# A block of the first expert's second 128 rows is computed ahead of the block list

## The edit

A block XB, the second 128 rows of the first expert, is done right behind block 0, ahead of the list. Its number stands as one more index, NB, of the tables; in all counts of semaphores it is the second block, and the blocks of the list are counted one further (`seq`). If the count of the first expert among the first 12 tiles is at least 256, the flag `whole` is 1; then the list has one block fewer (`cum` less `whole`), and its block 1 starts at the third 128 rows. If not, the list keeps all its blocks. The first expert's weights are loaded into set 1, which lies over the attention's x, and not into set 0 behind the first mixture's last uses; the second expert's go to set 0. The 24 matmuls on ones are gone. ScalarE takes over the copies from PSUM of the two blocks ahead (relu and high parts), VectorE does the low parts in the middle of the table. The row of chosen experts is compared against numbers in PSUM.

```diff
-    SPARE = NB - NT
+    NR = NT - 1
+    SPARE = NB - NR
...
+    def seq(b):
+        if isinstance(b, int):
+            return 1 if b == XB else b + (b > 0)
+        return b + 1
...
-    SPLITS = {2: [0], 3: [1, 2], 4: [3], 5: [4, 5], 6: [6], 7: [7], 8: []}
+    SPLITS = {1: [], 2: [3, 4], 3: [5], 4: [6], 5: [7], 6: [], 7: [], 8: []}
...
@@ SyncE @@
-            reload(E1, 0, v1, v2, e)
-            reload(E1, 1, v1, v2, e)
+            sp.wait_ge(sem("xg_ready"), LAST + 1)
+            load_w(1, v1, v2, e, 0)
+            load_w(1, v1, v2, e, 1)
             sp.wait_ge(sem("scattered"), 16 * TP)
             sp.dma_start(meta[:, 0, :], token_of[ds(e * N, P), :]).then_inc(meta_in[0], 16)
-            reload(E1, 2, v1, v2, e)
-            reload(E1, 3, v1, v2, e)
+            sp.dma_start(meta[:, XB, :], token_of[ds(e * N + P, P), :]).then_inc(meta_in[0], 16)
+            for c in range(2, NW):
+                load_w(1, v1, v2, e, c)
             e_next = expert(1)
             sp.wait_ge(sem("h_psum"), FT * (LAST + 1))
             for c in range(NW // 2):
-                load_w(1, v1, v2, e_next, c)
-            sp.wait_ge(rows_in[0], 16)
+                load_w(0, v1, v2, e_next, c)
+            sp.wait_ge(rows_in[0], 32)
             store_x(NG - 1, 0)
             store_x(NG - 1, 1)
             for c in range(NW // 2, NW - 1):
-                reload(E1, c, v1, v2, e)
+                reload(E1, c, v1, v2, e_next)
...
-                if n == 2:
-                    for c in range(NW // 2, NW):
-                        load_w(1, v1, v2, e_next, c)
@@ GpSimd @@
-            for c in range(NW // 2):
-                split_lo(0, (E1 - 1) * NW + c, c)
-            for t in range(TP, NT - 1):
-                scatter(t)
-            scatter(NT - 1)
-            for c in range(NW // 2, NW):
-                split_lo(0, (E1 - 1) * NW + c, c)
+            scatter(TP)
+            split_place(0, [0, 1])
+            scatter(TP + 1)
+            split_place(0, [2, 3])
+            scatter(TP + 2)
+            split_place(0, [4, 5])
+            scatter(TP + 3)
+            split_place(0, [6, 7])
+            scatter(NT - 2)
+            scatter(NT - 1)
+            split_place(1, [0, 1, 2])
@@ ScalarE @@
+            act.wait_ge(sem("xT_psum"), 2)
+            sc.activation(xThi_r[:, :, :], psum[:, XT_B, :].rearrange("x (r t) -> x r t", r=KT), ACT.Copy)\
+                .then_inc(sem("xThi_ready"), 1)
+            take_ahead_h(0, 0)
             gate_exp(NT - 1)
...
+            place1(0)
+            take_ahead_h(0, 1)
+            place1(1)
+            take_ahead_hThi(0, 0)
+            take_ahead_hThi(0, 1)
+            take_ahead_h(1, 0)
...
@@ VectorE @@
-                vec.tensor_copy(topf[:, :], logits[:, 0:1])
+                ids = psum[:, bank, 64:64 + E2]
+                vec.tensor_copy(ids, expert_id[:, :])
...
-                vec.tensor_scalar(chosen[:, :], expert_id[:, :], topf[:, 0:1], None, ALU.is_equal)\
-                    .then_inc(sem("chosen_ready"), 1)
+                vec.tensor_scalar(chosen[:, :], ids, topf[:, 0:1], None, ALU.is_equal).then_inc(sem("chosen_ready"), 1)
...
-                vec.tensor_tensor(chosen_sum[:, :], chosen_sum[:, :], chosen[:, :], ALU.add)\
+                again = psum[:, bank, 72:72 + E2]
+                then(vec.tensor_scalar(again, psum[:, bank, 64:64 + E2], topf[:, 0:1], None, ALU.is_equal),
+                     "again_ready", t + 1)
+                vec.tensor_tensor(chosen_sum[:, :], chosen_sum[:, :], again, ALU.add)\
...
+                vec.tensor_scalar(whole[:, :], rank_[:, 0:1], float(2 * P), None, ALU.is_ge)
...
             choose(NT - 1, 2, G_B[2])
+            dve.wait_ge(sem("xThi_ready"), 2)
+            vec.tensor_tensor(xTlo_r[:, :, :], psum[:, XT_B, :].rearrange("x (r t) -> x r t", r=KT), xThi[:, :, :],
+                              ALU.subtract).then_inc(sem("xT_ready"), 1)
             assign(NT - 1, G_B[2], last=True)
...
+            chain(vec.tensor_scalar(cum, cum, whole[:, 0:1], None, ALU.subtract))
...
+            take_ahead_hTlo(0, 0)
+            take_ahead_hTlo(0, 1)
+            chain(vec.scalar_tensor_tensor(sb, twice[:, :], 1.0, sb, ALU.is_equal, ALU.add))
...
-            take_h(0)
-            take_hT(0)
+            take_ahead_hTlo(1, 0)
+            take_result(0)
+            take_ahead_hTlo(1, 1)
             rows_arrive(1)
             take_rows(1)
...
@@ TensorE @@
             first_block(0, [2])
+            for kt in range(KT):
+                last = tr(psum[:, XT_B, kt * P:(kt + 1) * P], rows1[:, kt * P:(kt + 1) * P], ident[:, :])
+            last.then_inc(sem("xT_psum"), 1)
...
-            for _ in range(24):
-                mm(psum[:, HT_B, :], ones[:, :], ones[:, :].unsqueeze(1).to_broadcast([P, 4, P]), start=True, stop=True)
...
+            first_product(XB, [0])
+            transpose_h(0, first=True)
+            first_product(XB, [1])
+            second_product(0, range(0, 4))
+            transpose_h(XB)
+            second_product(0, range(4, FT))
+            second_product(XB, range(0, 4))
+            transpose_rows(1)
+            second_product(XB, range(4, 6))
             pe.wait_ge(sem("table_ready"), 1)
-            transpose_h(0, first=True)
-            second_product(0, range(0, 4))
-            transpose_rows(1)
-            second_product(0, range(4, 6))
             first_product(1)
             transpose_rows(2)
-            second_product(0, range(6, FT))
+            second_product(XB, range(6, FT))
             transpose_h(1)
```

More of the change, by code:

```diff
@@ L150, in chunked_attention_then_two_moes @@
     pair_f = pair[:, :, :].bitcast(F32)
-    meta = small("meta", [P, NB, 2], U32)
+    meta = small("meta", [P, NB + 1, 2], U32)
     meta_f = meta[:, :, :].bitcast(F32)
@@ L378, in _ @@
                     done = sp.value_load(tab[0:1, ds(TAB_CUM + e - 2, 1)], min_val=0, max_val=NB)
-                    through, split = sp.snap(done + 1), [sp.snap(NW * (E1 + e - 2) + NW // 2 * (i + 1)) for i in range(2)]
+                    through, split = sp.snap(done + 2), [sp.snap(NW * (E1 + e - 2) + NW // 2 * (i + 1)) for i in range(2)]
                     for i, products in enumerate(("l1b_psum", "l2_psum")):
@@ L446, in _, with split_place @@
                 scatter(t)
+            gp.memset(rows1[:, :], 0.0).then_inc(sem("rows1_zeroed"), 1)
             for i in range(TG):
                 pool.wait_ge(x_out[i], 16 * (NG - 2))
[L450 to L453, removed]
-            for c in range(NW // 2):
-                split_lo(0, (E1 - 1) * NW + c, c)
-            for t in range(TP, NT - 1):
-                scatter(t)
+            pool.wait_ge(meta_in[0], 32)
+            pool.wait_ge(sem("rows1_zeroed"), 1)
+            for b, to in ((0, rows0), (XB, rows1)):
+                gp.indirect_dma_start(to[:, :], None, x_rows[0:TP * P, :],
+                                      bass.IndirectOffsetOnAxis(ap=meta[:, b, 0:1], axis=0),
+                                      bounds_check=TP * P - 1, oob_is_err=False).then_inc(rows_in[0], 16)
+            def split_place(p, cs):
+                for c in cs:
+                    split_lo((p + 1) % 2, (E1 - 1 + p) * NW + c, c)
+            scatter(TP)
[7 more added lines that the diff above has]
+            scatter(NT - 2)
             scatter(NT - 1)
-            for c in range(NW // 2, NW):
-                split_lo(0, (E1 - 1) * NW + c, c)
+            split_place(1, [0, 1, 2])
             for i in range(TG):
@@ L466, in _ @@
                     gather(n, b)
-                if n >= 2:
-                    for c in SPLITS[n]:
-                        split_lo(1, E1 * NW + c, c)
+                split_place(1, SPLITS[n])
             def store_block(b):
-                pool.wait_ge(sem("row_done"), b + 1)
+                pool.wait_ge(sem("row_done"), seq(b) + 1)
                 gp.indirect_dma_start(out, bass.IndirectOffsetOnAxis(ap=meta[:, b, 0:1], axis=0),
-                                      rows[:, b, :], None, bounds_check=N - 1, oob_is_err=False)\
+                                      rows_x if b == XB else rows[:, b, :], None, bounds_check=N - 1, oob_is_err=False)\
                     .then_inc(sem("stored"), 16)
@@ L600, in group @@
                         split_hi(0, after, f // 2 - 2)
+                    if last and f in (5, 7):
+                        split_hi(1, 1, f // 2 - 2)
                 if t0 is not None:
@@ L606, in group @@
                     take_xhi(n + 1, following)
[L607 to L611, removed]
+                if gated is not None and not last:
+                    gate_exp(gated * TG + 1)
                     gate_exp(gated * TG + 2)
                 if after is not None:
-                    for c in range(2, NW // 2 if gated is not None else NW - 1):
+                    for c in range(2, NW - 1):
                         split_hi(0, after, c)
@@ L630, in _ @@
                 group(n0 + g, g + 1, gated=g - 1)
```

(83 more changed lines are left out.)

84 lines of the change are left out of this document (51 added, 33 removed).

## The computation

```python
# x: 2304 x 512, from attention (4 x 8 heads x 576 x 64, chunks of 64) and the first mixture
logits = x @ w_gate                                # 512 x 8
expert_idx = np.argmax(logits, axis=1)
probs = np.exp(logits - logits.max(-1, keepdims=True))
probs /= probs.sum(-1, keepdims=True) + 1e-09
gate_w = probs[np.arange(N), expert_idx]
for e in range(E):                                 # 8 experts, w1 512 x 1024, w2 1024 x 512
    mask = expert_idx == e
    h = np.maximum(x[mask] @ w1[e], 0.0)
    out[mask] = gate_w[mask, None] * (h @ w2[e])
```

## Where the time went without the edit

| | us |
|---|---|
| median of 3 runs | 1203.65 (1202.77 to 1204.95) |
| the profiled execution's own time | 1203.25 |
| its span | 1201.6 |
| TensorE matmul busy | 1181.4 (98%) |
| VectorE busy | 521.7 (43%) |
| GpSimd busy | 312.4 (26%) |
| ScalarE busy | 260.1 (22%) |
| share of TensorE in the chain that ended last | 94% |

### Its profile

One profiled execution on the slowest core, in us unless ns is written; L12 is line 12 of the kernel. 1 busy time (PEld: TensorE's weight loads), 2 busy tenths in 40 slices (PEclk: granted clock), 3 DMA queues, 4 the chain that ended last, 5 costly groups with the idle time before them and its releaser, 6 DMA issues.

```text
span 1201.6 us, 18334 instructions
## 1 busy us (share of the span) xinstructions
PE 1181.4 (98%) x6231; PEld 1048.1 (87%) x6232; DVE 521.7 (43%) x1127; ACT 260.1 (22%) x404; POOL 312.4 (26%) x189
## 2 busy tenths in 40 slices
PE   9999999999999999999999999999998999999996
PEld 7998998999999999999999998899976888888885
DVE  5542442422222222222222238888655555555553
ACT  3222222233111113211111311121231014023230
POOL 6400000015000005100000601100257859068490
PEclk9999999999999999999999999999998999999998
DMA  9313222042000003000001300000364445044440
GB/s 361 116 54 105 90 67 105 30 139 78 1 0 0 0 0 120 20 0 0 0 0 35 105 27 27 0 26 26 108 165 134 137 134 206 0 171 157 161 161 19
DMA packets 51247, 92.65 MB, mean 77 GB/s; under 512 B 8271, under 2 KB 32975, under 8 KB 51090
## 3 DMA queue, kind: packets, MB, share of 16 engines
q1 hardware_dynamic: 45938, 78.63, 19.7%
q0 software_dynamic: 4416, 11.30, 2.9%
q10 hardware_dynamic: 864, 2.36, 0.5%
HBM read 82.65 MB, written 10.92 MB: 78 GB/s over the span
## 4 chain that ended last, share of the span: by engine, by line
PE 94%; DVE 2%; ACT 1%; POOL 1%; DMA 1%; issue 1%; ACTq 0%; DVEq 0%; POOLq 0%
PE psum L1157 15%; PE psum L1159 14%; PE psum L1158 14%; PE psum L1188 10%; PE psum L1190 10%; PE psum L1189 10%; PE psum L1364 3%; PE psum L1366 3%; PE psum L1365 3%; PE psum L1099 3%; PE psum L1084 2%; PE psum L1351 2%; PE psum L1329 1%; DVE xlo L693 1%; PE psum L1090 1%; POOL weights_r L419 1%
## 5 line engine op out<-in xcount | busy, mean ns | idle before, releaser
L419 POOL TENSOR_TENSOR weights_r<-weights,weights_r 128x1024 fp32r<-128x1024 f32 x96 | 232.4, 2443 | 662.0 <-ACT weights_r L570 660.9
L1157 PE MATMUL psum<-xhi,weights_r 128*128 128x384 f32 x768 | 259.2, 337 | 1.1 <-DVEq L720 0.4
L1159 PE MATMUL psum<-xhi,weights_r 128*128 128x384 f32 x768 | 256.9, 334 | 0.0
L1158 PE MATMUL psum<-xlo,weights_r 128*128 128x384 f32 x768 | 256.8, 334 | 0.0
L1188 PE MATMUL psum<-weights_r,hhi 128*128 128x512 f32 x576 | 227.3, 395 | 0.0
L1190 PE MATMUL psum<-weights_r,hlo 128*128 128x512 f32 x576 | 224.8, 390 | 0.0
L1189 PE MATMUL psum<-weights_r,hhi 128*128 128x512 f32 x576 | 224.4, 390 | 0.0
L731 DVE SCALAR_TENSOR_TENSOR hlo<-psum,hhi 128x384 fp32r<-128x384 f32 x192 | 106.6, 557 | 220.0 <-ACT hhi L565 220.0
L565 ACT ACTIVATE hhi<-psum 128x384 fp32r<-128x384 f32 x192 | 94.5, 492 | 483.5 <-PE psum L1159 482.9
L1157 PEld LDWEIGHTS psum<-xhi,weights_r 128*128 128x128 f32 x768 | 144.2, 188 | 4.3 <-DVE xlo L693 2.1
L1158 PEld LDWEIGHTS psum<-xlo,weights_r 128*128 128x128 f32 x768 | 144.3, 188 | 0.7
(11 more groups left out here) (172 smaller groups left out, 1174.1 us busy)
## 6 DMA issues: line engine op xcount, KB each, us to landing
weights<-in_moe_w SPq DMA_DIRECT2D x96, 512.0 KB, 5.7
qT<-in_q SPq DMA_DIRECT2D x18, 512.0 KB, 4.3
vbd<-in_v SPq DMA_DIRECT2D x15, 512.0 KB, 3.3
x_rows<-xfin SPq DMA_DIRECT2D x18, 256.0 KB, 5.0
kT<-in_k SPq DMA_DIRECT2D x15, 256.0 KB, 4.5
wg_row<-in_gate_rows SPq DMA_DIRECT2D x1, 2048.0 KB, 7.6
vbd<-in_v ACTq DMA_DIRECT2D x3, 512.0 KB, 9.6
kT<-in_k ACTq DMA_DIRECT2D x3, 256.0 KB, 5.9
```

Of the source, the lines that this page charges most:

```text
L419: gp.tensor_tensor(rounded(set_, 1, c), raw(set_, c), rounded(set_, 0, c).bitcast(F32), ALU.subtract).then_inc(sem("w_lo"), 1)
L1157: mm(out_, ahi, bhi, start=(i == 0), stop=False)
L1158: mm(out_, ahi, blo, start=False, stop=False)
L1159: last = mm(out_, alo, bhi, start=False, stop=(i == n - 1))
```

## Expected

The prediction took TensorE to bound the kernel, with its one loose place the hole after block 0's first product. Its terms, -12.3 + 1, were summed to about -11.5 us, giving 1192.2 us, between 1189.5 and 1197.5.

## On the chip

Faster: a run takes 1.2% less time than it did.

| | before | after |
|---|---|---|
| median | 1203.39 us (4 runs) | 1189.68 us (4 runs, 1188.62 to 1190.13) |
| the profiled execution's own time | 1203.25 | 1190.13 |
| its span | 1201.6 | 1188.1 |
| TensorE matmul busy | 1181.4 | 1172.5 |
| VectorE busy | 521.7 | 519.3 |

The ratio is 0.9883, with a 95% interval from 0.9866 to 0.9900: 13.7 us less.

A forecast was written before the change was run, and what follows sets the result against it.

The forecast's parts named there:

- The main cause: TensorE's list: one block moves from it into the hole after block 0's first product, so it ends earlier: -12.3 us.
- The size of the hole: TensorE, 895.95 to 913.96: 18.0 us, block 0's own work about 5, so 13 us free, what a block needs.
- the arrival of the next rows: Block 1's rows start the list: block numbers about 2.7 us later, gather shortened by moved weight loads; net 0 to +3 us.
- The clock: TensorE enters the list warm, giving back 1 to 2 us, unless a remaining wait of 2 to 4 us halves the clock.
- The way to the other side: First expert lacks 256 early rows: list keeps all blocks, table later, about 1206 us; chance of slower 0.04.

## Afterwards

### Why the prediction had the cause right and the size 2 us short

**The main cause.** The kernel was 13.7 us faster because TensorE no longer runs one of the 23 blocks in its list, at 12.29 us each, and does that block's work in a hole of 18 us where it had run matmuls on ones and waited for VectorE and for a gather. The prediction named this cause and sized it rightly (-12.3 us). With the flag held so that the list kept all its blocks, and the block ahead still computed, the time was 1201.1 us: the shorter list alone is worth 11.4 us.

**The size of the hole.** The prediction had put 13 us of free time against a block of 12.29 and taken its work as free. The outcome was right; the reading was rough. Block 0's own work in the hole was 12 matmuls and 8 transposes, 3.5 us at the full clock and not 5, so 14.5 us were free, of which the earlier rows then took 1.4. The changed kernel has 60 product matmuls and 16 transposes of the two blocks, 15.2 us of work, in the 16.0 us from 896.59 to 912.58. With 45 of the block's 48 product matmuls left out (10.2 us of work) the kernel got no faster but 3.3 us slower, since TensorE waited 4.78 us and then ran at the lower clock; with 2.7 us of matmuls on ones added it got 2.35 us slower.

**The step that failed: the arrival of the next rows.** Beside the -12.3 us of the block the prediction's sum has one more term, +1 us, made of "net 0 to +3 us" for this arrival and 1 to 2 us given back by the clock. What it stands for measured -2.3 us, and with the end of the kernel, which the sum leaves out, -1.5. So the gain was 13.7 us and not 11.5 (-12.3 + 1 is -11.3, which the prediction rounds up). For the arrival it had sized the loss, a table 2.7 us later (measured: 2.51), but not the gain on the other side, which it named without a number: the gather no longer shares the DMA engines with 2 MB of weights issued just ahead of it. It took 3.55 us and not 7.00, so the rows came 1.4 us earlier. The trace before had the numbers: a DMA share of 0.59 in that stretch, and a gather of 7.0 us where the median of all 25 gathers, from issue to landing, was 3.8. The loads moved away in the kernel before were worth 3.5 us by themselves (1199.8 us), some 0.9 of it by the clock, and copies of the same size put back 2.2 us ahead of the gather in the changed kernel cost 5.1 us (1194.8).

**The clock.** Expected: 1 to 2 us given back, unless a wait of 2 to 4 us remained. No such wait remained, and 0.94 us came back between the rows and block 1's first product (3.20 us and not 4.14). With the hole of the kernel before filled by matmuls on ones this stretch was shorter by the same 0.95 us, though the whole time (1203.5 us) did not fall. With its weights loaded early and nothing filled it was 0.91 shorter, so the full clock may be owed to the earlier rows as much as to the filled hole. It was not more because VectorE's two copies of the transposed rows then end the stretch.

**A term left out: the end.** With a block less in a list of fixed room, one more spare block has to be passed. From the last result to the end it took 10.84 us and not 10.06. Room for one block less brought this back to 9.97. The sum as it should have stood: -12.3 - 1.4 - 0.9 + 0.8 = -13.8 us, against -13.5 between the two spans. The missing 0.3 us lie between the list's first product and the last result, 11.96 us shorter and not 12.29; with room for one block less this stretch was 12.33 us shorter.

**A part passed over.** The prediction said nothing of the row of chosen experts being compared in PSUM. It is no gain, but the rest depends on it: in the changed kernel with the SBUF form the time was 1198.0 us, 8.3 us of the 13.7 lost, and in the kernel before the PSUM form alone did nothing (1203.6). The change moves GpSimd's subtractions of the first expert's weights into the stretch in which VectorE chooses the experts. There three tiny VectorE instructions whose operands all lie in SBUF were held until a pair of GpSimd's subtractions was done, up to 5.08 us for 8 columns. The Trainium skill states this: the page "SBUF — State Buffer", section "Who interferes with whom", has VectorE and GpSimd share one pair of ports, held by one of them at a time, for a VectorE instruction with two SBUF inputs or in a mode that uses both ports. The traces agree as far as they go: the sum of the chosen rows has two SBUF inputs, the compare has one, and with its input in PSUM it was not held (0.23 us beside a subtraction). That the compare runs in a mode that uses both ports is not shown by itself. How long a hold lasts is not that of one GpSimd instruction: twice the held one got its turn only behind the second of two subtractions that followed each other, and once, in the kernel before, already behind the first (after 0.63 us). What decides this stays open. TensorE waited 5.5 us for two of the three and lost some 2.3 us more at the lower clock behind the longer wait, which is nearly all of the 8.3.

**The way to the other side.** Had the first expert had fewer than 256 rows early on, the prediction gave 1206 us, since it took the table for later and the rows with it. With the flag held at 0 on these inputs it was 1201.1, 2.3 us under the kernel before, because the list starts earlier. Inputs that really have fewer rows there were not run.

### What to carry to other kernels

Measure the hole between a phase that is known and one that depends on data, and put real work of its size there: here work was free up to the size of the hole, each us beyond it cost nearly its own time, and the hole left empty cost extra by the clock. Size what a moved load stops doing to its neighbours as well as what is added: a small gather or table load behind megabytes of bulk loads pays for all of them, so issue the bulk well before it (12 us or more ahead cost the gather nothing here) or no earlier than it (issued with it, 0.9 us). When a change moves GpSimd arithmetic beside VectorE work on a critical chain, look for VectorE instructions with all operands in SBUF and put an input in PSUM.

### What the runs showed of the hardware that was not expected

- A VectorE instruction on 128x8 elements with all operands in SBUF took 5.08 us beside two subtractions of GpSimd (128x1024 each), and 0.23 us alone. With its input in PSUM it took 0.23 us beside them too. In the kernel before the same instructions lasted 0.70, 2.15 and 0.63 us, and no matmul waited. There the last got its turn between two subtractions that followed each other; in the changed kernel two such instructions did not.
- Four DMAs of 512 KB issued 2.2 us ahead of a gather of 128 rows made it last 7.7 us, and loads of the same size 0.6 us ahead 7.0; issued at the same moment, 4.4; without them it lasted 3.5.
- The lower clock does not follow from the waits alone. In the kernel before TensorE stood at the lower level after 24 matmuls on ones and a wait of 2.12 us (its 8 transposes took 1.78 us); with the weights loaded early, after the same matmuls and the same wait of 2.12 us, it was at the full level (1.16 us). In a third kernel, which differs from the one before by VectorE's compare alone, it lay between (1.62 us) after the same wait. What decided it stays open.
